# Which engine issues the clearing of two DRAM buffers, and in how many pieces

## The diff under test

The two stores leave ScalarE. The sync engine waits until `zrow` is set, and after each of the loop's first six turns of head loads it issues one sixth of each clearing. The loop of loads ends one turn earlier, and the last pair of heads is loaded behind it. GpSimd's wait counts twelve stores instead of two. Each piece covers a contiguous range of 512 rows of `x_slots` and 256 rows of `y_rows`.

```diff
+    CLEARS = HEADS // 2 - 2
...
-            with sp.Fori(1, HEADS // 2) as turn:
+            slots_pieces = x_slots.rearrange("(n r p) c -> n p r c", p=P, n=CLEARS)
+            rows_pieces = y_rows.rearrange("(n r p) c -> n p r c", p=P, n=CLEARS)
+
+            def clear_piece(n):
+                sp.dma_start(slots_pieces[n, :, :, :],
+                             zrow[:, :].unsqueeze(1).to_broadcast([P, SLOTS // P // CLEARS, XC])).then_inc(zero_out, 16)
+                sp.dma_start(rows_pieces[n, :, :, :],
+                             zrow[:, 0:DM].unsqueeze(1).to_broadcast([P, NT // CLEARS, DM])).then_inc(zero_out, 16)
+
+            sp.wait_ge(zrow_set, 1)
+            with sp.Fori(1, HEADS // 2 - 1) as turn:
                 for side in range(2):
                     load_head(Head(turn, side))
+                clear_piece(turn - 1)
+            for side in range(2):
+                load_head(Head(HEADS // 2 - 1, side))
...
             step(g.iota(zrow[:, DM:XC].bitcast(I32), pattern=[[0, 1]], base=NO_TOKEN, channel_multiplier=0))
 
+            pool.sem_inc(zrow_set, 1)
...
-            pool.wait_ge(zero_out, 32)
+            pool.wait_ge(zero_out, 32 * CLEARS)
...
-            act.wait_ge(setup, setup_steps[0])
-            act.dma_start(x_slots.rearrange("(n p) c -> p n c", p=P),
-                          zrow[:, :].unsqueeze(1).to_broadcast([P, SLOTS // P, XC])).then_inc(zero_out, 16)
-            act.dma_start(y_rows.rearrange("(n p) c -> p n c", p=P),
-                          zrow[:, 0:DM].unsqueeze(1).to_broadcast([P, NT, DM])).then_inc(zero_out, 16)
             head(first, first=True)
```

More of the change, by code:

```diff
@@ L73, in hashed_attention_moe_kernel @@
     OUT_SPLITS = [0, 1, 3, 5, 7, 9]
+    CLEARS = HEADS // 2 - 2
+    assert SLOTS // P % CLEARS == 0 and NT % CLEARS == 0
     assert len(TURNS) == DC and EARLY + len(OUT_SPLITS) == CHUNKS
@@ L227, in hashed_attention_moe_kernel @@
         mean_turned = sem("mean_turned")
+        zrow_set = sem("zrow_set")
         zero_out = sem("zero_out")
```

## What the kernel has to compute

```python
mask = q_bucket[:, :, :, None] == k_bucket[:, :, None, :]      # batch 2, 8 heads, seq 768, dim 64
scores = np.where(mask, scale * q @ k.T, -1e9)
x = softmax(scores) @ v                                        # -> x: 1536 tokens x 512
# experts: 8, capacity 384 slots each
for i in range(N):
    e = expert_idx[i]
    if counts[e] < capacity:
        disp[e, counts[e]] = x[i]; pos[i] = counts[e]; counts[e] += 1; keep[i] = True
y = np.maximum(disp @ w1, 0) @ w2
out[i] = gate_w[i] * y[expert_idx[i], pos[i]] if keep[i] else 0
# then: h = out @ w_in; g = h * clip(h + 3, 0, 6) / 6; g @ w_out
```

## Where the time went without the edit

| | |
|---|---|
| median of three runs | 896.1 us |
| span of the profiled execution | 893.7 us |
| TensorE matmul busy | 779.6 us (87%) |
| VectorE busy | 496.8 us (56%) |
| ScalarE busy | 382.4 us (43%) |
| GpSimd busy | 271.5 us (30%) |
| issue of the `y_rows` clearing (line 732), share of the chain that ended last | 4% |
| `x_slots` clearing: size, time to landing | 6156.0 KB, 57.8 us |
| `y_rows` clearing: size, time to landing | 3072.0 KB, 64.9 us |
| q load of a head: size, median time to landing | 192.0 KB, 2.8 us |

### Its profile

How to read it: one execution, slowest core, us unless ns; L and a number is a source line. 1 busy time by engine, 2 the same in 40 slices (tenths; PEclk the granted TensorE clock), 3 DMA queues, 4 the chain that set the end, 5 groups by cost and what they waited for, 6 DMA issues and landing times.

```text
span 893.7 us, 13633 instructions
## 1 busy us (share of the span) xinstructions
PE 779.6 (87%) x4821; PEld 659.7 (74%) x4821; DVE 496.8 (56%) x874; ACT 382.4 (43%) x668; POOL 271.5 (30%) x267
## 2 busy tenths in 40 slices
PE   3059999898989899815999999995999999999998
PEld 2047767676767666514999999985989898989896
DVE  5057887878788887772555666654614050505050
ACT  2026555554546465402555555554514141515050
POOL 4006686868677685851010100000000000000000
PEclk8559999999999999966999999996999999999999
DMA  8993000000010000055456656537010101000000
GB/s 239 151 227 120 28 26 27 26 26 26 26 52 27 26 9 1 1 197 202 167 218 222 216 209 225 204 114 262 1 48 1 47 0 47 0 24 1 24 1 23
DMA packets 36064, 78.09 MB, mean 87 GB/s; under 512 B 3775, under 2 KB 9919, under 8 KB 35520
## 3 DMA queue, kind: packets, MB, share of 16 engines
q1 hardware_dynamic: 28096, 61.88, 20.5%
q10 hardware_dynamic: 5696, 9.48, 5.2%
q0 software_dynamic: 2240, 6.30, 1.8%
HBM read 58.76 MB, written 19.94 MB: 88 GB/s over the span
## 4 chain that ended last, share of the span: by engine, by line
PE 68%; DVE 12%; issue 7%; ACT 5%; ACTq 4%; DMA 2%; POOL 1%; SPq 0%; DVEq 0%; POOLq 0%
PE score_ps L1384 13%; PE score_ps L1385 13%; PE score_ps L1386 13%; ACTq L732 4%; PE out_pair L1384 4%; PE out_pair L1385 4%; PE out_pair L1386 4%; ACT probs L684 3%; DVE probs_hi L935 2%; PE out_pair L1289 2%; DVE rowmax L911 2%; PE prep_ps L1187 2%; PE score_ps L1222 2%; PE out_pair L1274 2%; PE prep_ps L1373 1%
## 5 line engine op out<-in xcount | busy, mean ns | idle before, releaser
L568 POOL TENSOR_TENSOR probs_lo<-probs,probs_hi 128x768 fp32r<-128x768 f32 x62 | 117.7, 1918 | 79.2 <-ACT probs_hi L688 79.2
L1384 PE MATMUL score_ps<-w_hi,h_hi 128*128 128x512 f32 x320 | 125.7, 393 | 0.0
L1386 PE MATMUL score_ps<-w_hi,h_lo 128*128 128x512 f32 x320 | 124.7, 390 | 0.0
L1385 PE MATMUL score_ps<-w_lo,h_hi 128*128 128x512 f32 x320 | 124.7, 390 | 0.0
L1089 DVE TENSOR_TENSOR w_lo<-w_raw,w_hi 128x1024 fp32r<-128x1024 f32 x72 | 85.8, 1221 | 20.9 <-ACT w_hi L698 20.8
L1143 DVE SCALAR_TENSOR_TENSOR gated<-tclip,score_ps 128x256 f32<-128x256 f32 x48 | 20.2, 421 | 135.9 <-ACT tclip L805 135.6
L1384 PE MATMUL score_ps<-xT_hi,w_hi 128*128 128x256 f32 x320 | 93.8, 293 | 2.0 <-DVE xT_lo L1136 1.0
L911 DVE TENSOR_REDUCE rowmax<-score_ps 128x1 f32<-128x768 f32 x96 | 89.7, 949 | 5.7 <-PE score_ps L1222 4.7
L1384 PE MATMUL out_pair<-xT_hi,w_hi 128*128 128x256 f32 x320 | 92.8, 290 | 0.0
L1385 PE MATMUL score_ps<-xT_lo,w_hi 128*128 128x256 f32 x320 | 92.6, 289 | 0.0
L1386 PE MATMUL score_ps<-xT_hi,w_lo 128*128 128x256 f32 x320 | 92.5, 289 | 0.0
(11 more groups left out here) (178 smaller groups left out, 1619.2 us busy)
## 6 DMA issues: line engine op xcount, KB each, us to landing
w_raw<-in_moe_w SPq DMA_DIRECT2D x32, 1024.0 KB, 6.9
x_slots<-zrow ACTq DMA_DIRECT2D x1, 6156.0 KB, 57.8
rows_in<-x_slots SPq DMA_DIRECT2D x8, 513.0 KB, 8.8
w_raw<-in_moe_w_in SPq DMA_DIRECT2D x4, 1024.0 KB, 6.6
w_raw<-in_moe_w_out SPq DMA_DIRECT2D x4, 1024.0 KB, 11.5
q_raw<-in_q SPq DMA_DIRECT2D x16, 192.0 KB, 2.8
k_raw<-in_k SPq DMA_DIRECT2D x16, 192.0 KB, 2.9
v_raw<-in_v SPq DMA_DIRECT2D x16, 192.0 KB, 2.4
```

The source lines that it names most:

```text
L568: g.tensor_tensor(probs_lo[:, kc, :], probs[:, kc, :], probs_hi[:, kc, :].bitcast(F32), ALU.subtract).then_inc(lo_done_p, 1)
L1384: mm(out_tile, lhs[0], rhs[0], start=first, stop=False)
L1385: mm(out_tile, lhs[0], rhs[1], start=False, stop=False)
L1386: return mm(out_tile, lhs[1], rhs[0], start=False, stop=last)
```

## Measured

Change in run time: -3.4%.

| | before | after |
|---|---|---|
| median of 4 runs | 895.8 us | 865.8 us |
| lowest to highest | 893.4 to 899.4 | 863.5 to 867.0 |
| ratio (95% interval) | | 0.9657 (0.9635 to 0.9678) |
| span of the profiled execution | 893.7 us | 864.1 us |

The account below looks back on a forecast made before the run. The prediction took ScalarE's instruction stream as the bound, held 39.22 us by the second clearing store's issue. 896.1 us less VectorE's 31.9 us wait gave 864.2 us, with only tenths added; forecast 864.0 us, range 860 to 869.

Parts of the forecast that it names:

- The step from ScalarE's hold to the gain: At head 1, ScalarE's q copy moves from 50.90 to near 19.0 us, ending VectorE's 31.89 us wait.
- TensorE starts slowly in both kernels: After its restart at 50 us TensorE runs at half clock; the same climb after the change adds only a few tenths.
- the same sum: Whole kernel: 896.1 us less VectorE's wait of 31.9 us at head 1 gives 864.2 us.
- The slack of the head loads: Next even head's q load, behind each piece: some 16.5 us to spare, against about 10 us per piece.
- The rival of the prediction: Sync engine's queue: pieces land in 30 us, q some 13 us late in six turns, 942 us; slower chance 0.02.
- The term that was off by 2 us: VectorE's wait at head 1: all 31.9 us become gain, with no loss per turn beyond tenths of a microsecond.

## Looking back

### Why the prediction was right

**The step from ScalarE's hold to the gain held.** The prediction read that ScalarE stood 39.2 us in the issue of the second clearing store, that VectorE waited 31.9 us for ScalarE's copy of the turned q of head 1, and that the wait would go. It forecast 864.0 us (860 to 869); the kernel takes 865.8 us, 30.0 us less than before. In the trace that copy moved from 50.90 to 19.13 us. The prediction also took it that TensorE starts slowly in both kernels and for equally long, and that holds: its matmuls became faster 16.6 us after the copy before and 16.4 us after it now.

**The main cause.** The gain is the stand-still of the compute engines from 21 to 51 us, and its main cause is the hold of ScalarE, worth some 24 of the 30 us by itself; a second delay hid behind it. First, the issue of the second whole store held ScalarE's queue until 50.9 us. ScalarE held for 36.7 us by idle copies, with no store in flight and the pieces on the sync engine, gave a kernel of 890.5 us: about 24 us over the changed kernel. Second, 9.4 MB of zeros went beside 4 MB of weights and the first loads, so that q and k of head 2 landed at 47.8 and 50.0 us instead of 21.1 and 21.6. With the hold gone but the `x_slots` store left whole at its place the kernel took 880.4 us, some 15 us over the changed kernel, with VectorE waiting 17.2 us for q and k. The two do not add up: the late loads had landed by 50.0 us, just before ScalarE came free at 50.9, so in the kernel before they cost nothing on top of the hold. The change removes both.

**What the prediction left out.** It had a term only for the first delay. It took for granted that with ScalarE free everything else would be on time; in the old trace the q load of head 2 took 39.6 us to land, which nobody waited for, because ScalarE came free only 3 us after it had landed. Had the change removed the hold and left the large store at its place, the same sum would have missed by half of the gain: 864 against 880.4. The sum came out because small pieces, begun at 49.6 us, also leave the early loads alone; the prediction did not reckon with that, and to this extent its figure is luck. The later start does most of it: with `x_slots` still whole but issued 26 us later, at 36.9 us, the kernel took 871.3 us, some 4 us over the changed kernel. No run sent small pieces early.

**The slack of the head loads was the right bound.** The prediction gave a piece about 10 us and the q load behind it 16.5 us to spare. The `x_slots` part of a piece lands in 7.7 us (median), the q load behind the first piece landed in 7.4 us, and from head 5 to head 14, with five pieces written, the kernel takes 183.2 us against 183.4 before. With the zeros in two pieces the q loads behind them took 25.5 and 23.8 us, VectorE waited 12.4 us for them in two heads, and the kernel took 876.9 us. The rival of the prediction, 942 us by pieces of 30 us, is thus real in kind but needs larger pieces.

**Pieces and place, not the engine.** The pieces issued by ScalarE gave 867.9 us, which the intervals cannot tell from the change. The whole stores issued by the sync engine, ahead of the loads of head 2, gave 908.2 us, 1.2% slower than before: the sync engine was held 35.4 us, and then 22.5 us in its next load. The Trainium skill, "DMA: Bandwidth & Descriptors", section "Issuing engines are not separate DMA queues", says that several issuing engines only save the time to initiate a transfer, "which is usually small relative to the DMA itself". These runs differ: the issue took 39.2 of the store's 64.9 us, and it did so behind another large store in the same queue; behind a store of half the size the same kind of issue took 1.8 us, behind one of a sixth 0.4 us.

**The term that was off by 2 us.** The wait of 31.9 us was to become 31.9 us of gain; it became 29.6 us in the traces. 2.3 us went in two stretches in which the granted clock of TensorE was half, in heads that ran at full clock before. The prediction had expected nothing lost there. A stretch of this kind also stood in the run with ScalarE held by idle copies, at 60 to 63 us, with no byte moved and no piece issued yet; so pieces are not needed for one. What brings them was not settled.

### What to carry to other kernels

The issue of a large store can hold an engine for most of the time that the store ahead of it in the same queue takes (here 39.2 us behind a store that landed in 57.8); it is the second of two that pays, so cut both, and issue each piece where the engine's next load has time to spare. Before counting the end of such a hold as gain, look at what else landed late in its shadow: a transfer that takes 39.6 us to land and has no waiter can be the next bound. Size a piece by the slack of the load that stands behind it (here some 19 us from the issue of q to its first use, for pieces of 1.5 MB behind which q landed in 7.4 to 8.1), and keep it out of the stretch in which the first weights and inputs come in.

### What the runs showed of the hardware

The zeros of the two buffers are written at different rates. In the kernel before, the windows at 56 to 60 us, with `x_slots` under way (rows of 2052 bytes), and at 66 to 70 us, when mostly `y_rows` is left (2048 bytes):

```profile
66.00:70.00 4.00, 4.00 (x19) 3.23 (x18) 2.24 (x4) 3.04 (x5) 0.00 (x0) 0.78 0.99 353
56.00:60.00 4.00, 2.95 (x9) 1.61 (x8) 3.52 (x6) 0.26 (x1) 0.00 (x0) 0.50 1.02 171
```

The DMA engines are fully busy in both, at 353 and 171 GB/s. The pieces agree: 512 KB of `y_rows` alone landed in 3.2 us (median, in the run with the `x_slots` store whole at its old place), 1026 KB of `x_slots` in 7.7 us. The row length is the difference in view; it was not varied by itself. The rate may also depend on what moves beside a store, which no run separates: in the kernel before, with the first weights and head loads still under way beside the zeros, the windows from 31 to 44 us show 76 to 158 GB/s with the DMA engines busy all the same (shares 0.80 to 1.23).

The first whole store, of 6.3 MB, is taken in 0.42 us, though it needs 57.8 us to land; only the issues behind it are held. How long depends on how much is under way in the queue: with a piece of 4.7 MB its second part and the q load behind it held the sync engine for 1.8 and 8.1 us, with a piece of 1.5 MB for 0.4 and 0.6 us.
